# Half the stationary columns for one of ten matmuls in a split-precision MLP chain

**Trace summary.** The page is one execution under the profiler, slowest core; times in us unless marked ns, Lnnn a source line. Parts: engine busy times, 40 slices in busy tenths (PEclk is TensorE's granted clock), DMA queues, the critical chain, the costliest instruction groups (busy, mean ns, idle before and its releaser), DMA issues.

```text
span 1227.6 us, 13953 instructions
## 1 busy us (share of the span) xinstructions
PE 1205.1 (98%) x5120; PEld 967.4 (79%) x5120; DVE 920.2 (75%) x969; ACT 620.2 (51%) x658; POOL 53.9 (4%) x36
## 2 busy tenths in 40 slices
PE   4999999999999999999999999999999999999998
PEld 2888888888888888888888888888888888888886
DVE  7888786877777777777777867778687777776665
ACT  3674555545555454554545545455544555545444
POOL 3472000000000000000000000000000000000000
PEclk8999999999999999999999999999999999999999
DMA  4220000000000000000000000000000000000000
GB/s 133 86 61 14 1 26 0 0 26 0 26 0 21 4 0 26 0 26 0 0 26 0 26 0 0 26 0 26 0 0 26 0 26 0 9 5 5 9 1 26
DMA packets 13727, 20.21 MB, mean 16 GB/s; under 512 B 1424, under 2 KB 5520, under 8 KB 13712
## 3 DMA queue, kind: packets, MB, share of 16 engines
q1 hardware_dynamic: 13568, 20.00, 5.3%
q10 hardware_dynamic: 144, 0.01, 0.0%
HBM read 13.71 MB, written 6.29 MB: 16 GB/s over the span
## 4 chain that ended last, share of the span: by engine, by line
PE 98%; DVE 1%; DMA 0%; ACT 0%; issue 0%; SPq 0%; DVEq 0%; ACTq 0%
PE h_ps L515 49%; PE acc_b L548 10%; PE acc_b L541 10%; PE acc_a L547 10%; PE acc_a L539 10%; PE acc_a L540 10%; DVE conv_b L357 1%; DVE conv_a L357 0%; DMA xwin_b<-x_win 0%; DVE conv_b L355 0%; DVE hidden L404 0%; DVE in_lo_a L445 0%; ACT hidden L274 0%; DVE in_b L448 0%; DVE out_b L396 0%
## 5 line engine op out<-in xcount | busy, mean ns | idle before, releaser
L284 ACT CAST g_hi<-hidden 128x1024 fp32r<-128x1024 f32 x256 | 269.2, 1051 | 371.6 <-DVE hidden L409 244.4
L413 DVE TENSOR_TENSOR g_lo<-hidden,g_hi 128x1024 fp32r<-128x1024 f32 x256 | 313.2, 1223 | 128.0 <-ACT g_hi L284 127.5
L404 DVE SCALAR_TENSOR_TENSOR hidden<-hidden,h_ps 128x1024 f32<-128x1024 f32 x128 | 156.2, 1221 | 111.3 <-ACT hidden L274 111.2
L515 PE MATMUL h_ps<-in_hi_a,win_hi_a 128*128 128x512 f32 x512 | 204.7, 400 | 16.5 <-DVE in_lo_a L445 15.4
L274 ACT ACTIVATE hidden<-h_ps,three 128x1024 f32<-128x1024 f32 x128 | 142.9, 1117 | 131.9 <-PE h_ps L515 131.9
L515 PE MATMUL h_ps<-in_b,win_hi_b 128*128 128x512 f32 x512 | 203.8, 398 | 1.8 <-DVE in_b L448 1.8
L515 PE MATMUL h_ps<-in_hi_a,win_lo_a 128*128 128x512 f32 x512 | 204.4, 399 | 0.0
L515 PE MATMUL h_ps<-in_lo_a,win_hi_a 128*128 128x512 f32 x512 | 204.2, 399 | 0.0
L515 PE MATMUL h_ps<-in_b,win_lo_b 128*128 128x512 f32 x512 | 203.8, 398 | 0.0
L541 PE MATMUL acc_b<-g_hi,wout_b 128*128 128x512 f32 x512 | 203.0, 396 | 0.0
L548 PE MATMUL acc_b<-g_lo,wout_b 128*128 128x512 f32 x512 | 203.0, 396 | 0.0
(11 more groups left out here) (47 smaller groups left out, 857.8 us busy)
## 6 DMA issues: line engine op xcount, KB each, us to landing
xwin_a<-x_win SPq DMA_DIRECT2D x16, 259.0 KB, 2.8
raw_in<-w_in SPq DMA_DIRECT2D x8, 512.0 KB, 4.7
out_t<-out_a SPq DMA_DIRECT2D x16, 256.0 KB, 2.6
raw_out<-w_out SPq DMA_DIRECT2D x8, 384.0 KB, 3.6
xwin_b<-x_win SPq DMA_DIRECT2D x16, 129.5 KB, 3.0
out_t<-out_b SPq DMA_DIRECT2D x16, 128.0 KB, 2.3
taps<-tap_w ACTq DMA_DIRECT2D x1, 7.0 KB, 2.3
```

Source lines behind the costliest of these rows:

```text
L284: nc.scalar.copy(g_hi[:, g % PARTS, :], hidden[:, g % 2, :]).then_inc(hi_ready, 1)
L404: nc.vector.scalar_tensor_tensor(out=v, in0=v, scalar=6.0, in1=h_ps[g % 2][:, :], op0=ALU.min, op1=ALU.mult).then_inc(g_ready, 1)
L413: nc.vector.tensor_tensor(g_lo[:, g % PARTS, :], hidden[:, g % 2, :], g_hi[:, g % PARTS, :].bitcast(F32), ALU.subtract).then_inc(lo_ready, 1)
L515: mm = nc.tensor.matmul(dst, w[m][:, f], x[src][:, :], start=(a and n == 0), stop=(b and n == len(passes) - 1))
```

**Timings so far.**

| what | value |
|---|---|
| median of 3 runs | 1227.66 us (1227.56 to 1228.3) |
| span of the profiled execution | 1227.6 us |
| TensorE matmul, busy | 1205.1 us (98%), 5120 matmuls |
| TensorE weight load, busy | 967.4 us (79%) |
| VectorE / ScalarE / GpSimd, busy | 920.2 (75%) / 620.2 (51%) / 53.9 us (4%) |
| granted TensorE clock, 24 to 30 us | 0.50 |
| granted TensorE clock, 600 to 604 us | 1.00 |
| TensorE's waits in total | 15.4, 1.8 and 1.1 us, one each, at the start |

**Task.**

```python
out = np.einsum('hk,bskhg->bshg', w, x_unf)      # softmax weights over 7 taps, 2 x 4096 tokens x 192
x = out.reshape(B * S, D)
h = x @ moe_w_in;  g = h * np.clip(h + 3.0, 0.0, 6.0) / 6.0;  x = g @ moe_w_out
h = x @ moe2_w_in; g = np.where(h > 0.0, h, np.exp(np.minimum(h, 0.0)) - 1.0); out = g @ moe2_w_out
```

**Modification.** The matmuls of g's low part into acc_b take only the 64 stationary columns with the high part of the weights, and write only partitions 0 to 63 of acc_b. The product of low part and low part (columns 64 to 127) is so left out of the result. For the group's last chunk, the matmul of g's high part into acc_b is moved behind them to the group's end, where it still takes all 128 columns; it carries the end of the accumulation and the signal.

```diff
                 for c in range(CPG):
-                    nc.tensor.matmul(acc_b[acc][:, :], wout_b[m][:, f, :], x, start=first, stop=False)
+                    if c < CPG - 1:
+                        nc.tensor.matmul(acc_b[acc][:, :], wout_b[m][:, f, :], x, start=f == 0, stop=False)
                 pe.wait_ge(lo_ready, base + g + 1)
                 for c in range(CPG):
...
-                    mm = nc.tensor.matmul(acc_b[acc][:, :], wout_b[m][:, f, :], x, start=False, stop=end)
-                mm.then_inc(parts_used, 1)
+                    nc.tensor.matmul(acc_b[acc][0:DB, :], wout_b[m][:, f, 0:DB], x, start=False, stop=False)
+                f, (x, _) = f0 + CPG - 1, parts(CPG - 1)
+                nc.tensor.matmul(acc_b[acc][:, :], wout_b[m][:, f, :], x, start=False,
+                                 stop=final).then_inc(parts_used, 1)
```

More of the change, by code:

```diff
@@ L533, in second_product, with parts @@
                     pe.wait_ge(w_split, 2 * (2 * PIECES * m + g + 1) + 2)
+                def parts(c):
+                    cols = slice(c * TOK, (c + 1) * TOK)
+                    return g_hi[:, g % PARTS, cols], g_lo[:, g % PARTS, cols]
+                f0 = g * CPG
+                final = f0 + CPG == CHUNKS
                 pe.wait_ge(hi_ready, base + g + 1)
                 for c in range(CPG):
[L536 to L539, removed]
+                    f, (x, _) = f0 + c, parts(c)
+                    nc.tensor.matmul(acc_a[acc][:, :], wout_hi_a[m][:, f, :], x, start=f == 0, stop=False)
                     nc.tensor.matmul(acc_a[acc][:, :], wout_lo_a[m][:, f, :], x, start=False, stop=False)
-                    nc.tensor.matmul(acc_b[acc][:, :], wout_b[m][:, f, :], x, start=first, stop=False)
+                    if c < CPG - 1:
+                        nc.tensor.matmul(acc_b[acc][:, :], wout_b[m][:, f, :], x, start=f == 0, stop=False)
                 pe.wait_ge(lo_ready, base + g + 1)
                 for c in range(CPG):
[L544 to L547, removed]
-                    mm = nc.tensor.matmul(acc_b[acc][:, :], wout_b[m][:, f, :], x, start=False, stop=end)
-                mm.then_inc(parts_used, 1)
+                    f, (_, x) = f0 + c, parts(c)
+                    nc.tensor.matmul(acc_a[acc][:, :], wout_hi_a[m][:, f, :], x, start=False,
+                                     stop=final and c == CPG - 1)
+                    nc.tensor.matmul(acc_b[acc][0:DB, :], wout_b[m][:, f, 0:DB], x, start=False, stop=False)
+                f, (x, _) = f0 + CPG - 1, parts(CPG - 1)
+                nc.tensor.matmul(acc_b[acc][:, :], wout_b[m][:, f, :], x, start=False,
+                                 stop=final).then_inc(parts_used, 1)
             def first_start():
```

**Estimate beforehand.** TensorE's matmul pace was taken to bound the kernel, with load and hand-over setting the 234 ns step. 512 narrow steps falling to 213 ns save 10.8 us: 1227.7 - 10.8 = 1216.9, predicted 1217 us, range 1214 to 1232.

**Outcome.** The kernel needs nearly the same time, 0.17% less.

| | before | after |
|---|---|---|
| median time, 16 runs each | 1227.61 us (1227.42 to 1228.3) | 1225.41 us (1225.21 to 1228.17) |
| ratio of the times | | 0.9983, 95% interval 0.9976 to 0.999 |
| span of the profiled execution | 1227.6 us | 1226.4 us |
| weight load, busy | 967.4 us | 940.4 us |
| mean distance of two matmul starts, all but the first 50 and the last 30 us | 234.29 ns | 233.83 ns |

The change takes off 2.2 us, a fifth of the 10.8 us that was forecast. The profiled execution of after took 1228.17 us, more than its median: it ran longer at half clock in its first 40 us (granted clock 0.87 there, 0.91 before). A step means here the distance between the starts of two successive matmuls.

The account below looks back on a forecast made before the run.

Parts of the forecast that it names:

- the 10.8 us that was forecast: Low-part matmuls into acc_b: 512 steps each 21 ns shorter with 64 loaded columns, from 1227.7 to 1216.9 us.
- TensorE's pace is the time: Whole kernel: TensorE is 98% of the chain that ended last, so a change of matmul pace goes straight into the time.
- the 21 ns a step beyond 512 columns at 2.4 GHz: Full-clock matmul steps: 234 ns against a stream of 213 ns; the excess was taken to be load and hand-over.
- The sum of 190 and 44 ns: Full-clock matmul steps: a load of 190 ns and its 44 ns hand-over were taken to make up the 234 ns.
- at half clock the step is just the columns at 1.2 GHz: Half-clock matmul steps: 427 ns each, just 512 columns at 1.2 GHz, with a load of 330 ns.
- nothing changes: Low-part matmuls into acc_b: no gain if the 21 ns aren't the narrow load's; a time within 0.2% had chance 0.22.
- a fixed cost of each matmul: All matmuls at full clock: the 21 ns belong to each matmul, so fewer loaded columns gain nothing; no separate chance given.
- one of the full-width load that follows: After the narrow matmuls: the 21 ns belong to the next 128-column load, so there is no gain; no separate chance given.
- A change within 0.2%: Whole kernel: the time stays within 0.2% of before, chance 0.22.
- the likeliest case: Whole kernel: faster by over 0.2%, chance 0.6, with 10.8 us less and 1217 us predicted.
- The slow side: Four shape changes a group empty the array, 166 ns each, 1024 in all: 170 us, 1398 us; slower by over 0.2%, 0.18.

**Why the prediction failed.**

**That TensorE's pace is the time** was right. It was 98% of the chain before and after, with no wait in the steady part, and the time of each kernel with narrow matmuls followed its mean step: 0.46 ns less in 5120 steps is 2.4 us, and 2.2 us were measured.

**That the 21 ns a step beyond 512 columns at 2.4 GHz are the load and its hand-over** was the step that failed. From it came the forecast of 512 steps of 213 ns and 10.8 us. The main cause of the small outcome is that a step doesn't wait for its weight load: the load of 64 columns took 134 ns in place of 188, and the steps stayed at 234 ns (mean 233.83 against 234.29). The sum of 190 and 44 ns that gave 234 was no chain; a load starts with the matmul before it, so load and gap add up to the step, whatever sets it. Shorter streams proved it: with 384 stream columns in ten matmuls of a group and all 128 columns loaded, their steps were 175 ns, shorter than the load of 188 ns itself. What sets a step of 234 ns are its 512 stream columns in fp32r, at 0.458 ns each: at 384 columns it fell to 0.75 of itself, 175 to 176 ns, and with bf16 operands of the same shape to 215.8 ns. Ten matmuls in a row that load only a quarter of the columns, 32, still took 231 ns each, so it is the stream that counts and not the load. Whether the rate is that of reading four bytes or of something else in fp32r isn't shown. The change left the stream as it was.

**That at half clock the step is just the columns at 1.2 GHz** (427 ns, with a granted clock of 0.50) was read rightly and fits this: the clock then gives a column 0.83 ns, more than the 0.458 ns that the stream took at full clock, so nothing is held up there.

**That "nothing changes"**, the case given for a fixed cost of each matmul or for one of the full-width load that follows, was nearly the outcome, 0.18% off, but for another reason. There is no fixed cost of that size, but one for each stream column, and ten narrow matmuls in a row, with no full-width load between them, still took 231.5 ns each. A change within 0.2% had been given a chance of 0.22, and the 10.8 us of the likeliest case were five times the 2.2 us measured. The time fell within the range of 1214 to 1232 us, but this range held no change as well, so that says nothing for the mechanism.

**What remains of the gain**, 2.2 us, is the narrow shape's and not the moved matmul's: the move alone took 1227.44 us, the narrow shape alone 1225.21 us. It isn't in proportion to anything that was varied: one narrow matmul in a group gave 1225.49 us, two with 96 columns 1222.23 us, ten with 32 columns 1223.5 us. In the trace before, the steps repeat in a cycle of seven, from 231 to 238 ns and 1640 ns in all; after the change the four steps from a group's first narrow matmul on break it and take 9.2 ns less than four mean steps, or 2.4 us in 256 groups. Why they do stays open; a shortened stream, load-bound steps and the order of the matmuls are ruled out.

**The slow side**, an array that empties at each change of shape, at 170 us, didn't come, since in fp32r steps of 64 and 128 columns follow each other at 230 to 236 ns. Such a stall exists elsewhere. With 64 in place of 128 rows for ten matmuls of a group, in six of eight groups, the two steps at each change took some 320 to 340 ns and the kernel 1299.2 us. With bf16 low parts, changes between 64 and 128 columns in bf16 took 320 to 336 ns each and the kernel 1351.88 us; with the same matmuls padded to 128 columns it took 1213.02 us. The Trainium skill, TensorEngine Tiling (Array Packing), "Key Properties", says that a change of the tiling mode drains the engine. Those two kernels agree with it, though their traces show the longer steps and not a drain itself. For fp32r, the Trainium skill, PSUM — Partial Sum Buffer, "The four PSUM rules", has it that float32r matmuls force the full column group in the instruction. That would make 64 and 128 columns one mode, and the traces fit it, though none shows the instruction's field.

**What to carry to other kernels.**

A load that starts with the matmul before it and ends before the next one is no evidence for or against being the limit, since the load and the gap behind it always add up to the step. Compare steps at two stream lengths or with two types before pricing the load. In this fp32r kernel, bound by TensorE, fewer stationary columns gave 0.2 to 0.6%, the most where all ten matmuls were cut and part of the sum was left out; bf16 for the low part of g and its weights, at full width, gave 1.2%. In bf16, keep the shape of successive matmuls the same, if need be by padding with zeros: here that was 139 us.

**What the runs showed of the hardware.**

- At a granted clock of 1.00 an fp32r matmul with 512 stream columns takes 234.3 ns a step and one in bf16 215.8 ns; with 384 columns in fp32r it takes 175 to 176 ns. The fp32r step doesn't hang on the rows (231 to 238 ns with 64 partitions inside a block) and hardly on the loaded columns (231 ns with 32 or 64 in ten matmuls in a row).
- Steps of fp32r matmuls with 512 stream columns and 128 loaded ones repeat in a cycle of seven (237, 238, 231, 234, 235, 233, 232 ns); matmuls with 32 to 112 loaded columns break it, and the mean step falls by 0.5 to 1.4 ns.
- A weight load in fp32r took 188 ns for 128 columns, 134 for 64 and 108 for 32, some 0.84 ns a column and a constant. Such a load of 188 ns was hidden even behind steps of 175 ns. The Trainium skill, TensorE: Matmul & The Clock Gate, "LDWEIGHTS", gives P/1.2 ns for P columns, by estimate 53 ns for 64; this agrees with the difference of 54 ns between 128 and 64 columns, but not with the whole.
- A change between 64 and 128 columns cost nothing in fp32r. In bf16 it cost 104 ns (to 64) and 120 ns (to 128) a step.
- A change between 64 and 128 rows cost 370 ns there and back in fp32r.
- A change between fp32r and bf16 at full shape cost some 10 ns there and back.
